# Last stage of an attention, experts and gated-MLP kernel: the 64-row tails of two batches in one product, and another order of the first products

## What was changed

The row product of an even batch leaves its tail out. The gated values of that tail are written as columns 576 to 639, right behind the columns 512 to 575 where the following odd batch puts its own tail, and the odd batch's fifth product takes 128 rows: 64 of its own and 64 of the even batch. The residual rows of the even tail are moved by a DMA into the upper half of the odd batch's fifth tile, and the two halves are stored by two DMAs. Small statistics tiles move into a shared scratch buffer. At the entry, 28 filling matmuls stand in place of 24, only the first tile is transposed before the first product, the eight matmuls of that product on the high part of the input come next, then the second tile's transposes, then the four matmuls on the low part.

```diff
--- before.py
+++ after.py
@@ -37,7 +37,7 @@
 IN_COLS = DC * 2 * G
 TURN, BUFS = 6, 3
 SKIP = NT
-ENTRY_FILLS = 24
+ENTRY_FILLS = 28
 AT_SG = IN_COLS + DC * D
 DENSE = DC * 2 * G + DC * D + QT * S
@@ -1526,12 +1526,13 @@
     v = sb("v", [P, QT, G])
     v_parts = [t[:, DC * F:DC * F + QT * G].rearrange("p (t g) -> p t g", t=QT) for t in w1]
     u_t = sb("u_t", [P, DC, S])
-    gated_parts = [sb(f"gated_{part}", [P, DC, S], F32R) for part in ("high", "low")]
+    gated_parts = [sb(f"gated_{part}", [P, DC, S + TAIL], F32R) for part in ("high", "low")]
     spatial = route["scratch"][:, 2 * QT * D + S:2 * QT * D + 2 * S].rearrange("p (h s) -> p h s", h=2)
-    stats = sb("stats", [P, QT, 6])
-    moments = sb("moments", [P, QT, 2])
-    var_eps = sb("var_eps", [P, QT])
-    rstd = sb("rstd", [P, QT])
+    SMALL_AT = 2 * QT * D + 2 * S
+    stats = route["scratch"][:, SMALL_AT:SMALL_AT + 6 * QT].rearrange("p (t s) -> p t s", t=QT)
+    moments = route["scratch"][:, SMALL_AT + 6 * QT:SMALL_AT + 8 * QT].rearrange("p (t s) -> p t s", t=QT)
+    var_eps = route["scratch"][:, SMALL_AT + 8 * QT:SMALL_AT + 9 * QT]
+    rstd = route["scratch"][:, SMALL_AT + 9 * QT:SMALL_AT + 10 * QT]
     exponent = sb("exponent", [P, 1])
     prob_b = sb("prob_b", [P, QT])
     ones, ident, prob = route["ones"], route["ident"], route["prob"]
@@ -1555,7 +1556,7 @@
     v_high_done, v_split = sem("v_high_done"), sem("v_split")
     mixed, biased, gated, gated_high_done, gated_split = (
         sem("mixed"), sem("biased"), sem("gated"), sem("gated_high_done"), sem("gated_split"))
-    row_done, row_out, stored = sem("row_done"), sem("row_out"), sem("stored")
+    row_done, row_out, stored, tail_moved = sem("row_done"), sem("row_out"), sem("stored"), sem("tail_moved")
     passed = sem("passed_g")
     FIRST_BANKS = [ps_r[:, 0, :], ps_r[:, 1, :], ps_v[:, 0, :], ps_v[:, 1, :], ps_r[:, 0, :]]
     A_ITEMS = QT + 2 * DC
@@ -1583,6 +1584,27 @@
         cols = y_t[part][:, :, P * t:P * t + P]
         return cols if t < FULL else cols.rearrange("p c (h q) -> p c h q", h=2)
+    def tiles_out(b):
+        return FULL if b % 2 == 0 else QT
+    def out_before(b):
+        return (FULL + QT) * (b // 2) + FULL * (b % 2)
+    def stored_after(b):
+        return 64 * (b // 2) + (16 if b % 2 == 0 else 64)
+    def gated_pieces(b, half):
+        if half == 1 and b % 2 == 0:
+            return [(slice(HALF, FULL * P), slice(HALF, FULL * P)), (slice(FULL * P, S), slice(S, S + TAIL))]
+        return [(slice(HALF * half, HALF * half + HALF), slice(HALF * half, HALF * half + HALF))]
     def batch_rows(dram, b, at, n):
         return dram[b * S + at:b * S + at + n, :]
@@ -1597,18 +1619,29 @@
             if last:
                 for t in range(QT):
-                    sp.wait_ge(row_out, QT * b + t + 1)
+                    sp.wait_ge(row_out, out_before(b) + t + 1)
                     sp.dma_start(batch_rows(io["out"], b, P * t, rows(t)), y[par][0:rows(t), t, :]).then_inc(stored, 16)
-                sp.wait_ge(stored, 32 * b + 16 * QT)
+                store_even_tail(b)
+                sp.wait_ge(stored, stored_after(b - 1) + 16 * (QT + 1))
                 return
-            sp.wait_ge(row_out, QT * b + QT)
+            if par == 0:
+                sp.wait_ge(y_scaled, QT * b + QT)
+                sp.dma_start(y[1][TAIL:P, FULL, :], y[0][0:TAIL, FULL, :]).then_inc(tail_moved, 16)
+            sp.wait_ge(row_out, out_before(b) + tiles_out(b))
             sp.sem_inc(passed, 1)
             sp.dma_start(batch_rows(io["out"], b, 0, FULL * P).rearrange("(t p) d -> p t d", p=P), y[par][:, 0:FULL, :]).then_inc(stored, 16)
-            sp.dma_start(batch_rows(io["out"], b, FULL * P, TAIL), y[par][0:TAIL, FULL, :]).then_inc(stored, 16)
-            sp.wait_ge(stored, 32 * b + 32)
+            if par == 1:
+                sp.dma_start(batch_rows(io["out"], b, FULL * P, TAIL), y[1][0:TAIL, FULL, :]).then_inc(stored, 16)
+                store_even_tail(b)
+            else:
+                sp.wait_ge(tail_moved, 16 * (b // 2) + 16)
+            sp.wait_ge(stored, stored_after(b))
             if b + 2 < B:
                 load(b + 2, par)
+        def store_even_tail(b):
+            sp.dma_start(batch_rows(io["out"], b - 1, FULL * P, TAIL), y[1][TAIL:P, FULL, :]).then_inc(stored, 16)
         for scattered, count in all_scattered:
             sp.wait_ge(scattered, count)
@@ -1673,9 +1706,10 @@
                         nc.scalar.copy(v_parts[0][:, t, :], v[:, t, :]).then_inc(v_high_done, 1)
             for i in range(V_ITEMS):
                 c, half = divmod(i, 2)
-                cols = slice(HALF * half, HALF * half + HALF)
                 act.wait_ge(gated, V_ITEMS * b + i + 1)
-                nc.scalar.copy(gated_parts[0][:, c, cols], u_t[:, c, cols]).then_inc(gated_high_done, 1)
+                for src, dst in gated_pieces(b, half):
+                    done = nc.scalar.copy(gated_parts[0][:, c, dst], u_t[:, c, src])
+                done.then_inc(gated_high_done, 1)
             if not last:
                 y_high(b + 1)
@@ -1724,7 +1758,13 @@
                     y_low(b + 1, range(4))
                 if not last and t == 4:
                     y_low(b + 1, range(4, QT))
-                dve.wait_ge(row_done, QT * b + t + 1)
+                if t >= tiles_out(b):
+                    continue
+                if t == FULL:
+                    r = P
+                    dve.wait_ge(tail_moved, 16 * (b // 2) + 16)
+                dve.wait_ge(row_done, out_before(b) + t + 1)
                 nc.vector.tensor_tensor(y[par][0:r, t, :], ps_r[0:r, t % 2, :], y[par][0:r, t, :], ALU.add).then_inc(row_out, 1)
         def normalise(b, t):
@@ -1740,10 +1780,10 @@
         def gated_low(b, i):
             c, half = divmod(i, 2)
-            cols = slice(HALF * half, HALF * half + HALF)
             dve.wait_ge(gated_high_done, V_ITEMS * b + i + 1)
-            nc.vector.tensor_tensor(gated_parts[1][:, c, cols], u_t[:, c, cols], gated_parts[0][:, c, cols].bitcast(F32),
-                                    ALU.subtract).then_inc(gated_split, 1)
+            for src, dst in gated_pieces(b, half):
+                done = nc.vector.tensor_tensor(gated_parts[1][:, c, dst], u_t[:, c, src], gated_parts[0][:, c, dst].bitcast(F32), ALU.subtract)
+            done.then_inc(gated_split, 1)
         for t in range(QT):
@@ -1765,6 +1805,18 @@
             nc.tensor.matmul(out, lhs(0), rhs(1), start=False, stop=False)
             return nc.tensor.matmul(out, lhs(1), rhs(0), start=False, stop=last)
+        def first_product():
+            pe.wait_ge(y_high_done, 1)
+            for w in range(2):
+                for c in range(DC):
+                    nc.tensor.matmul(ps_a[:, 1, 0:G], y_t[0][:, c, 0:P], w_in[w][:, c, G:2 * G], start=(w == 0 and c == 0), stop=False)
+            turn_tile(0, 0, 1)
+            pe.wait_ge(y_split, 1)
+            for c in range(DC):
+                last = nc.tensor.matmul(ps_a[:, 1, 0:G], y_t[1][:, c, 0:P], w_in[0][:, c, G:2 * G], start=False, stop=(c == DC - 1))
+            return last
         def turn_tile(b, par, t):
             r = rows(t)
@@ -1788,17 +1840,19 @@
         for _ in range(ENTRY_FILLS):
             nc.tensor.matmul(ps_a[:, 0, :].rearrange("p (a c) -> p a c", a=4), ones[:], ones[:].unsqueeze(1).to_broadcast([P, 4, P]),
                              start=True, stop=True)
-        for t in range(2):
-            turn_tile(0, 0, t)
+        turn_tile(0, 0, 0)
         def body(b, par, k, last_batch):
             at = A_ITEMS * b
             for t in range(QT):
-                pe.wait_ge(y_split, QT * b + (t + 1 if b == 0 else 2 if t == 0 else QT))
+                if b == 0 and t == 0:
+                    last = first_product()
+                else:
+                    pe.wait_ge(y_split, QT * b + (t + 1 if b == 0 else 2 if t == 0 else QT))
                 if t >= 2:
                     pe.wait_ge(a_out, at + t - 1)
-                for c in range(DC):
+                for c in range(DC) if b + t > 0 else ():
                     last = product(ps_a[:, (t + 1) % 2, 0:G], lambda p: y_t[p][:, c, P * t:P * t + P],
                                    lambda p: w_in[p][:, c, G:2 * G], c == 0, c == DC - 1)
                 last.then_inc(a_done, 1)
@@ -1838,15 +1892,16 @@
                     turn_tiles(b + 1, 1 - par, range(4))
                 if not last_batch and t == 4:
                     turn_tiles(b + 1, 1 - par, range(4, QT))
-                r = rows(t)
-                pe.wait_ge(row_out, QT * b if t < 2 else QT * b + t - 1)
+                if t >= tiles_out(b):
+                    continue
+                pe.wait_ge(row_out, out_before(b) + (0 if t < 2 else t - 1))
                 if t >= 2:
                     pe.wait_ge(gated_split, V_ITEMS * b + V_ITEMS)
                 for c in range(DC):
                     if t < 2:
                         pe.wait_ge(gated_split, V_ITEMS * b + 2 * c + 1)
```

(2 more changed lines are left out.)

## What the kernel has to compute

```python
def _moe2_ref(x, w_in, g_ln, w_sg, b_sg, w_out) -> np.ndarray:
    h = x @ w_in
    ...                                  # gelu, tanh form
    u, v = (h[..., :d_ff // 2], h[..., d_ff // 2:])
    mu = np.mean(v, axis=-1, keepdims=True)
    var = np.mean((v - mu) ** 2, axis=-1, keepdims=True)
    v_n = (v - mu) / np.sqrt(var + 1e-06) * g_ln
    v_s = np.einsum('ts,bsd->btd', w_sg, v_n) + b_sg[None, :, None]
    gated = u * v_s
    return (x + gated @ w_out).astype(np.float32)
```

## Baseline

| what | before |
|---|---|
| median of 3 runs | 906.03 us |
| profiled execution, its own time | 905.45 us |
| span of the profiled execution | 903.6 us |
| TensorE busy (share of the span) | 878.1 us (97%) |
| VectorE busy | 560.6 us (62%) |
| ScalarE busy | 416.8 us (46%) |
| TensorE waiting for VectorE from 650 us to the end | 2.4 us, at L1774, twice |
| granted clock, mean | 0.995 |

### Its profile

How to read it: one execution, slowest core, us unless ns; L and a number is a source line. 1 busy time by engine, 2 the same in 40 slices (tenths; PEclk the granted TensorE clock), 3 DMA queues, 4 the chain that set the end, 5 groups by cost and what they waited for, 6 DMA issues and landing times.

```text
span 903.6 us, 16239 instructions
## 1 busy us (share of the span) xinstructions
PE 878.1 (97%) x5998; PEld 752.3 (83%) x5998; DVE 560.6 (62%) x1205; ACT 416.8 (46%) x792; POOL 381.2 (42%) x347
## 2 busy tenths in 40 slices
PE   7999999999999989999999999999989999999998
PEld 6888888888878877888888887788879979899796
DVE  6988888878888637537753788570025535445443
ACT  5877777777677632433443433333323213132130
POOL 6464347745553224546655556544313204022000
PEclk9999999999999999999999999999999999999999
DMA  7233222342340055626654566530030030020101
GB/s 177 66 96 104 67 66 72 109 113 65 93 119 14 15 177 187 196 66 191 210 172 151 148 213 197 181 110 20 9 98 22 1 106 1 13 93 1 53 1 52
DMA packets 47900, 86.85 MB, mean 96 GB/s; under 512 B 8268, under 2 KB 16588, under 8 KB 47824
## 3 DMA queue, kind: packets, MB, share of 16 engines
q1 hardware_dynamic: 43664, 76.08, 28.7%
q0 software_dynamic: 4000, 9.45, 3.1%
q10 hardware_dynamic: 160, 0.30, 0.1%
HBM read 73.47 MB, written 15.99 MB: 99 GB/s over the span
## 4 chain that ended last, share of the span: by engine, by line
PE 53%; DVE 5%; DMA 4%; issue 1%; ACT 0%; DVEq 0%; SPq 0%; POOLq 0%
PE ps_y L1480 4%; PE ps_y L1481 4%; PE ps_y L1482 4%; PE ps_a L1764 4%; PE ps_a L1766 4%; PE ps_a L1765 4%; PE ps_h L1441 4%; PE ps_h L1443 4%; PE ps_h L1442 4%; DVE w_low L1374 3%; DMA w_raw<-in_w 3%; PE ps_r L1764 2%; PE ps_r L1765 2%; PE ps_r L1766 2%; PE ps_ht L1425 2%; PE ps_v L1764 2%
## 5 line engine op out<-in xcount | busy, mean ns | idle before, releaser
L555 ACT COPY probs_t<-ps_ring 128x512 f32<-128x512 f32 x192 | 105.0, 563 | 68.1 <-PE ps_ring L651 62.2
L856 DVE TENSOR_REDUCE max_tau<-ps_s 128x1 f32<-128x576 f32 x144 | 108.2, 751 | 25.3 <-PE ps_s L604 24.7
L1366 DVE CAST w_high<-w_raw 128x1024 fp32r<-128x1024 f32 (+1 forms) x63 | 65.6, 1057 | 89.0 <-PE ps_h L1443 43.4
L870 DVE SCALAR_TENSOR_TENSOR probs<-ps_s,floor,expd 128x576 f32<-128x576 f32 x144 | 116.6, 810 | 2.2 <-ACT expd L513 1.9
L513 ACT ACTIVATE expd<-ps_s,max_tau 128x576 f32<-128x576 f32 x144 | 107.9, 750 | 7.0 <-DVE max_tau L856 6.6
L603 PE MATMUL ps_s<-k_high,q_split 128*128 128x288 f32 x336 | 104.3, 329 | 2.7 <-DVE q_split L811 1.3
L682 PE MATMUL ps_ring<-probs_t,v_pair 128*64 128x144 f32 x1280 | 92.6, 291 | 0.0
L1374 DVE TENSOR_TENSOR w_low<-w_raw,w_high 128x1024 fp32r<-128x1024 f32 x66 | 88.9, 1367 | 3.2 <-POOL ids L1240 3.2
L604 PE MATMUL ps_s<-k_low,q_split 128*128 128x288 f32 x336 | 90.3, 292 | 0.0
L682 PEld LDWEIGHTS ps_ring<-probs_t,v_pair 128*64 128x64 f32 x1280 | 75.5, 136 | 10.8 <-issue 7.9
L1480 PE MATMUL ps_y<-w_high,hidden_t_high 128*128 128x512 f32 x200 | 80.8, 404 | 3.2 <-DVE w_low L1374 2.8
(11 more groups left out here) (278 smaller groups left out, 2071.1 us busy)
## 6 DMA issues: line engine op xcount, KB each, us to landing
w_raw<-in_w SPq DMA_DIRECT2D x63, 512.0 KB, 4.1
k_in<-in_k SPq DMA_DIRECT2D x28, 288.0 KB, 4.1
q_in<-in_q SPq DMA_DIRECT2D x28, 288.0 KB, 4.4
v_pair<-in_v SPq DMA_DIRECT2D x16, 256.0 KB, 2.7
x_rows_dram<-scratch SPq DMA_DIRECT2D x4, 1024.0 KB, 4.6
scratch<-in_dense SPq DMA_DIRECT2D x8, 384.0 KB, 5.7
scratch<-y_rows_dram SPq DMA_DIRECT2D x3, 1024.0 KB, 5.6
out<-scratch SPq DMA_DIRECT2D x3, 1024.0 KB, 4.4
```

The costliest lines, as they stand in the source:

```text
L856: nc.vector.tensor_reduce(max_tau[:, n % 4, 0:1], scores(n), AX_XY, ALU.max, negate=True).then_inc(maxed, 1)
L870: nc.vector.scalar_tensor_tensor(out=row_of(pair, w).rearrange("p (a c) -> p a c", a=2), in0=scores(n), scalar=floor[:, n % 4:n % 4 + 1], ...
```

## Expected

The prediction took TensorE to bound the last stage: 5.5 us (tails' products) + 1.0 (entry) - 0.3 (extra store) = 6.2 us off 906.0, which is 899.8 us, with a range of 896.5 to 903.0.

## Measured

Change in run time: -0.6%.

The kernel after took 899.33 us (median of 11 runs, 897.39 to 902.25); the kernel before, run beside it, 906.03 us (901.92 to 908.4, 11 runs). The ratio is 0.994, with a 95% interval of 0.9923 to 0.9957. The profiled execution took 898.97 us, with a span of 897.2 us.

What follows compares the result with a forecast made beforehand.

Steps and rivals of the forecast that it cites:

- The tails' product: Last stage, batch ends: two 64-row tail products instead of four, each twelve matmuls at 0.23 us, so 5.5 us go.
- What falls under TensorE's work: Last stage: added copies of pieces on ScalarE and VectorE and the move of tail rows hide under TensorE's work.
- the forecast's slow case: Half clock through both first products (3 us), TensorE waiting about 2 us at two batch changes, extra store: 907.5 us.
- The entry: Start of last stage: earlier high products and four more fills gain 1.0 us, between almost 1.9 and nearly nothing by clock.
- The wait for the second tile's split: At the entry, if the clock holds: this wait takes back some 0.4 us of the almost 1.9 us gained.
- The end: Very end of the kernel: one store more, issued behind another, costs 0.3 us.

## Review

### Why the prediction was right

The change makes the kernel 0.6% faster (899.33 us, ratio 0.994, 0.9923 to 0.9957) because TensorE, which behind the entry of the last stage waits for no other engine, has two products of twelve matmuls less to do. Putting two such products back into the new kernel, with all else as changed, brought it to 903.24 us beside 902.76 us for the kernel before, and the stretch of the stage behind the entry from 219.19 back to 224.65 us.

- **The tails' product: right, in mechanism and size.** The forecast was 5.5 us off, at 0.23 us a matmul whether the tile has 64 rows or 128. The stretch from the second tile's product to the last matmul became 5.37 us shorter, and with the tails' change alone, old entry kept, the kernel was at 0.9944 and, run again, at 0.9957 of the kernel before. The Trainium skill ("TensorE: Matmul & The Clock Gate", section "Step-by-step: what each phase is for") says that the array takes in one column of the streamed operand per cycle, so that throughput goes by the number of columns. The traces agree in that the pace is the same, 0.23 us from start to start, with 64 rows of output and with 128.
- **What falls under TensorE's work: right.** The pieces, the moved tail rows and the tail product's absence at a change of batch cost nothing that the stretch shows: with the twelve matmuls put back it is within 0.1 us of before. The stall of 2 us at each change of batch, in the forecast's slow case, did not come: from the second tile's product to the end the trace after shows no wait of TensorE for another engine. (The terms that the forecast gave for its slow case add up to 907.8 us with the extra store, and not to the 907.5 it names.)
- **The entry: right for the execution that was profiled, too large as a typical gain.** The forecast read a half-clock first product of 4.07 us as the rule and took 1.0 us for the entry, between 1.5 us if the clock held and nothing if it fell. The clock held, behind gaps of 0.53 and 0.67 us, and 1.54 us were gained between those two profiled executions. But with the old entry kept, two profiled executions also held full clock and needed 12.21 and 12.42 us for this stretch, as the new one does (12.27 and 12.32 us in two profiled executions of the kernel after). The new entry put alone into the kernel before gave 903.42 us against 903.0, a ratio of 1.0004 (0.9986 to 1.0021), which leaves no room for 1.5 us in every execution. The kernel before, profiled a second time, did fall to 1.2 GHz (14.27 us). So the new entry is worth about 1.5 to 2 us in an execution where the old one would fall, and nothing in the others; the share of these stays open.
- **What the new entry does, then, is insurance against late rows.** With the second tile's load issued last of the five, the old entry took 16.48 us at half clock and the new one 12.51 us at full clock, and the kernels 902.66 and 900.32 us. That the high products need only the first tile, as forecast, is what covers the wait: VectorE waited 2.91 us for the late rows while TensorE worked. How much of the 3.97 us the four added fills give was not tested with late rows.
- **The wait for the second tile's split: right.** Some 0.4 us were forecast. The third tile's transposes start at 672.84 us and take 0.35 us, and the second tile's product then waits for VectorE until 673.41 us, some 0.2 to 0.3 us. That is a little less than forecast. With the second tile's transposes moved between the halves of the high products the stretch was 12.03 us, 0.2 to 0.3 us less.
- **The end: right in kind, half the size.** 0.3 us was put to the second store; it took 0.69 us (2.67 to 3.36 us from the last residual sum to the end). Of it 0.52 us are the start behind the other store on one queue (894.39 against 893.87 us), and 0.17 us the second store's longer way from its issue to the end of the span (2.81 us against 2.64 before). With the second store on ScalarE's queue the end took 3.06 us, and with the two 64-row stores moved forward and one of 128 rows last, 2.41 us.

That the total came out so near, 6.2 us forecast and 6.7 us between the medians, is in part luck. Between the two profiled executions the entry gave 0.54 us more than forecast and the end cost 0.39 us more, which nearly cancel. Over many executions both terms were too favourable: the new entry alone gave no gain that could be measured, and the ratio says about 5.4 us off in all. And the kernel before was slower in that set of runs (906.03 us) than in the three later ones (902.76 to 904.8 us).

### What to carry to other kernels

On a TensorE-bound stage, look for products whose rows are not full: they cost what full ones cost, and joining two halves from different batches saves a whole product (2.73 us here) as long as the moves fall under other work. A half-clock stretch beside waits on loads may be in one profiled execution and not in the next, so take more than one before a gain is booked on it, and count a reordering that covers the wait as insurance. Put an added store anywhere but last: behind the last store it cost 0.69 us, and with both 64-row stores moved forward and a full 128-row store last the end was 2.41 us, shorter than the 2.67 us before.

### What had not been expected of the hardware

The clock of the same code at the same place differed between executions with nearly equal idle time: with 1.53 and 0.74 us idle before the first product it stayed at 2.4 GHz, with 1.52 and 0.90 us it went to 1.2 GHz for about 3 us. The Trainium skill ("TensorE: Matmul & The Clock Gate", the part on the HAM clock gate) says that one kernel run again starts with a different number of matmuls at the lower clock. The traces here show that whether the clock falls at all in the middle of a kernel can differ too: full clock in two profiled executions of the old entry and half in two.

A last store of 128 rows (256 KB) left the kernel 2.41 us after the last residual sum, one of 64 rows (128 KB) 2.67 to 2.74 us. The traces show where the larger one is quicker: its issue on the sync queue took 0.34 us against 0.49, and it landed 2.0 us after issue against 2.3. In the last 14 us of the kernel before, the 64-row store moved at most 217 GB/s in any fortieth of that time, the 128-row stores 363 to 392. Why half the rows move at little more than half the rate no run here shows.
